# An attention recurrence ahead of a two-layer MLP: scores from zero-padded key blocks, and a second bank for y

## What was changed

The keys of a pair of heads come from memory as two blocks of 128 columns, one for each head, with zeros in the rows of the other head. Each score product then uses rows 0 to 111 of the array in place of 48 rows, and both write one bank. `b_ps` becomes a second bank for y, used by every other batch, and the wait ahead of a batch's first y product asks for one batch less. The mask is applied to both heads in one instruction. A load grows from 2304 to 2816 columns, VectorE's product over the keys from 512 to 1024, the room for staged weights falls from seven slots to five, and the splits of the last two weight slices move from the start into the first MLP tile. `dq_sb` goes; its product is made in place. The core of the diff:

```diff
-KN0 = KT0 + PAIRS * CHUNK
+KN0 = KT0 + HEADS * CHUNK
-W1STAGE = (X2SLOTS * KT * TOK - LCOLS) // WCOLS
+W1STAGE = (X2SLOTS * KT * TOK - LCOLS - (LCOLS - RN0)) // WCOLS
...
+        def keys_of(j, b):
+            return loaded(j, b, KT0, KN0).rearrange("p (a i t) -> p a i t", a=PAIRS, i=2)
...  banks
-            first, second, y = a_ps, b_ps, y_ps
+            first, y = a_ps, (y_ps, b_ps)[b % 2]
             if isinstance(j, int) and j == 0:
-                if u % 2:
-                    first, second = acc[0], acc[1]
-                if b % 2:
-                    y = acc[2]
+                first = (a_ps, acc[0])[u % 2]
+                y = (y_ps, b_ps, acc[1], acc[2])[b]
...  stream (sync queue)
             load(1, 1)
-            for f in range(W1STAGE + W1_DVE + 1, FT):
+            for f in range(W1STAGE + W1_DVE + 1, W1STAGE + W1_EARLY):
                 reload_w1(f)
             load(1, 2)
+            for f in range(W1STAGE + W1_EARLY, FT):
+                reload_w1(f)
             load(1, 3)
...  gpsimd, batch
-                if not is_start(n):
-                    pool.wait_ge(du, n)
-                nc.gpsimd.tensor_tensor(dq3, rn, knh, ALU.mult).then_inc(rk, 1)
+                nc.gpsimd.tensor_tensor(rn3, rn3, knh, ALU.mult).then_inc(rk, 1)
...  scalar, mish_tile
+                    late = W1STAGE + W1_EARLY + f // 2 - 1
+                    if is_start(j) and f >= 2 and late < FT:
+                        split_weights(late)
...
-            for f in range(12, FT):
+            for f in range(12, W1STAGE + W1_EARLY):
                 split_weights(f)
...  make_hats
-                nc.vector.tensor_tensor(kt, kt, pi_sb[:, :, :], ALU.mult).then_inc(hats, 1)
+                nc.vector.tensor_tensor(kt, kt, pi_sb[:, :, :].unsqueeze(2).broadcast_to([P, PAIRS, 2, CHUNK]),
+                                        ALU.mult).then_inc(hats, 1)
...  mask_scores
-                for i in range(2):
-                    op = nc.vector.tensor_tensor(at_sb[:, u % 2, i, :], banks(j, u)[0][i], mask[:, :], ALU.mult)
-                op.then_inc(masked, 1)
+                both = mask[:, :].unsqueeze(1).broadcast_to([P, 2, CHUNK])
+                nc.vector.tensor_tensor(at_sb[:, u % 2, :, :], banks(j, u)[0], both, ALU.mult).then_inc(masked, 1)
...  unit_first
-                    rows = slice(HPAD * i, HPAD * i + HD)
-                    op = nc.tensor.matmul(scores[i], kt[rows, :], rt[rows, :], start=True, stop=True)
+                    op = nc.tensor.matmul(scores[:, i, :], keys_of(j, b)[0:PROWS, p, i, :], rt[0:PROWS, :],
+                                          start=True, stop=True)
...  unit_last
-                if p == 0 and tile0 and b >= 2:
-                    pe.wait_ge(x_rest, b - 1)
                 if p == 0 and not tile0:
-                    pe.wait_ge(x_rest, BATCH * j + b)
+                    pe.wait_ge(x_rest, BATCH * j + b - 1)
```

More of the change, by code:

```diff
@@ L64, in build @@
         x2_sb = sb("x2_sb", [P, X2SLOTS, KT, TOK])
-        hidden = sb("hidden", [P, 5, TOK])
+        hidden = sb("hidden", [P, 4, TOK])
         n_sb = hidden[:, 0:2, :]
@@ L69, in build @@
         y_sb = sb("y_sb", [P, DM])
-        dq_sb = sb("dq_sb", [P, DM])
         dv_sb = sb("dv_sb", [P, DM])
@@ L93, in build @@
         x2_flat = x2_sb[:, :, :, :].rearrange("p a b c -> p (a b c)")
-        first_loads = [hidden[:, :, :].rearrange("p a b -> p (a b)")[:, 0:LCOLS],
-                       x2_flat[:, W1STAGE * WCOLS:W1STAGE * WCOLS + LCOLS]]
+        second_end = W1STAGE * WCOLS + LCOLS - RN0
+        first_loads = [(hidden[:, :, :].rearrange("p a b -> p (a b)"), x2_flat[:, W1STAGE * WCOLS:second_end]),
+                       (x2_flat[:, second_end:second_end + RN0],
+                        x2_flat[:, second_end + RN0:second_end + LCOLS])]
         w1_stage = x2_sb[:, :, :, :].rearrange("p a b c -> p (a b c)")
@@ L181, in at, with loaded @@
             return slice(j, j + 1) if isinstance(j, int) else bass.ds(j, 1)
-        def loaded(j, b):
+        def loaded(j, b, start, stop):
             if isinstance(j, int) and j == 0 and b >= 2:
-                return first_loads[b - 2]
-            return ring[:, b % 2, :]
+                by_key, by_value = first_loads[b - 2]
+                return by_key[:, start:stop] if stop <= RN0 else by_value[:, start - RN0:stop - RN0]
+            return ring[:, b % 2, start:stop]
+        def keys_of(j, b):
+            return loaded(j, b, KT0, KN0).rearrange("p (a i t) -> p a i t", a=PAIRS, i=2)
         def wait_loaded(eng, j, b):
             if isinstance(j, int) and j == 0:
-                eng.wait_ge(first_in[b - 2] if b >= 2 else ring_in[b], 16)
+                eng.wait_ge(first_in[b - 2] if b >= 2 else ring_in[b], 32 if b >= 2 else 16)
             else:
@@ L201, in banks @@
         def banks(j, u):
-            b, p = divmod(u, PAIRS)
-            first, second, y = a_ps, b_ps, y_ps
+            b = u // PAIRS
+            first, y = a_ps, (y_ps, b_ps)[b % 2]
             if isinstance(j, int) and j == 0:
-                if u % 2:
-                    first, second = acc[0], acc[1]
-                if b % 2:
-                    y = acc[2]
-            kv0 = CHUNK + 2 * HD * (u % 2)
-            return [first[:, 0:CHUNK], second[:, 0:CHUNK]], first[:, kv0:kv0 + 2 * HD], y
+                first = (a_ps, acc[0])[u % 2]
+                y = (y_ps, b_ps, acc[1], acc[2])[b]
+            kv0 = 2 * CHUNK + 2 * HD * (u % 2)
+            scores = first[:, 0:2 * CHUNK].rearrange("p (i t) -> p i t", i=2)
+            return scores, first[:, kv0:kv0 + 2 * HD], y
         def y_parts(j, b):
@@ L329, in stream @@
             for b in range(2):
-                sp.dma_start(first_loads[b], source[0, 2 + b]).then_inc(first_in[b], 16)
+                by_key, by_value = first_loads[b]
+                sp.dma_start(by_key, source[0, 2 + b, :, 0:RN0]).then_inc(first_in[b], 16)
+                sp.dma_start(by_value, source[0, 2 + b, :, RN0:LCOLS]).then_inc(first_in[b], 16)
             for f in range(2, W1STAGE):
@@ L411, in batch @@
                 n = BATCH * j + b
-                rn = loaded(j, b)[:, RN0:RN0 + DM].rearrange("p (h d) -> p h d", h=HEADS)
-                kn = loaded(j, b)[:, KN0:KN0 + PAIRS * P]
+                rn = loaded(j, b, RN0, VN0)
+                kn = loaded(j, b, KN0, RN0)
                 knh = kn.rearrange("p (h d) -> p h d", h=HEADS)[:, :, 0:HD]
-                dq3 = dq_sb[:, :].rearrange("p (h d) -> p h d", h=HEADS)
+                rn3 = rn.rearrange("p (h d) -> p h d", h=HEADS)
                 wait_loaded(pool, j, b)
@@ L428, in batch @@
                                         ALU.mult).then_inc(ktok, 1)
-                nc.gpsimd.tensor_tensor(dq_sb[:, :], dq_sb[:, :], u_sb[:, :], ALU.mult).then_inc(rku, 1)
+                nc.gpsimd.tensor_tensor(rn, rn, u_sb[:, :], ALU.mult).then_inc(rku, 1)
             def batch_end(j, b):
                 n = BATCH * j + b
-                vn = loaded(j, b)[:, VN0:VN0 + DM].rearrange("p (h d) -> p h d", h=HEADS)
+                vn = loaded(j, b, VN0, LCOLS).rearrange("p (h d) -> p h d", h=HEADS)
                 dv3 = dv_sb[:, :].rearrange("p (h d) -> p h d", h=HEADS)
@@ L708, in make_hats @@
                 wait_loaded(dve, j, b)
-                rt = loaded(j, b)[:, RT0:RT0 + PAIRS * CHUNK].rearrange("p (a t) -> p a t", a=PAIRS)
-                kt = loaded(j, b)[:, KT0:KT0 + PAIRS * CHUNK].rearrange("p (a t) -> p a t", a=PAIRS)
+                rt = loaded(j, b, RT0, KT0).rearrange("p (a t) -> p a t", a=PAIRS)
+                kt = keys_of(j, b)
                 nc.vector.tensor_tensor(rt, rt, pw_sb[:, :, 0:CHUNK], ALU.mult)
-                nc.vector.tensor_tensor(kt, kt, pi_sb[:, :, :], ALU.mult).then_inc(hats, 1)
+                nc.vector.tensor_tensor(kt, kt, pi_sb[:, :, :].unsqueeze(2).broadcast_to([P, PAIRS, 2, CHUNK]),
+                                        ALU.mult).then_inc(hats, 1)
             def diag_sum(j, b):
@@ L719, in diag_sum @@
                     dve.wait_ge(dv, n)
-                nc.vector.tensor_reduce(du_sb[:, :], dq_sb[:, :].rearrange("p (h d) -> p h d", h=HEADS),
+                nc.vector.tensor_reduce(du_sb[:, :], loaded(j, b, RN0, VN0).rearrange("p (h d) -> p h d", h=HEADS),
                                         AX.X, ALU.add).then_inc(du, 1)
@@ L952, in unit_first @@
                 scores, kv, _ = banks(j, u)
[L953 to L956, removed]
+                rt = loaded(j, b, RT0 + p * CHUNK, RT0 + (p + 1) * CHUNK)
+                kn = loaded(j, b, KN0 + p * P, KN0 + p * P + PROWS)
+                vn = loaded(j, b, VN0 + 2 * p * HD, VN0 + 2 * (p + 1) * HD)
                 if p == 0:
@@ L982, in unit_last @@
                 tile0 = isinstance(j, int) and j == 0
-                rt = loaded(j, b)[:, RT0 + p * CHUNK:RT0 + (p + 1) * CHUNK]
-                if p == 0 and tile0 and b >= 2:
-                    pe.wait_ge(x_rest, b - 1)
```

(13 more changed lines are left out.)

## The computation

```python
def _attn_ref(r, k, v, w, u):           # (batch 4, heads 8, seq 768, head_dim 48)
    state = zeros((B, H, D, D)); y = zeros_like(r)
    for t in range(S):
        kt, vt, rt = k[:, :, t], v[:, :, t], r[:, :, t]
        cur = einsum('bhd,bhe->bhde', u[None] * kt, vt)
        y[:, :, t] = einsum('bhd,bhde->bhe', rt, state + cur)
        state = w[None, :, :, None] * state + einsum('bhd,bhe->bhde', kt, vt)
    return y
def _moe_ref(x, w_in, w_out):           # 3072 tokens, 384 -> 2048 -> 384
    h = x @ w_in
    sp = where(h > 20.0, h, log1p(exp(minimum(h, 20.0))))
    return (h * tanh(sp)) @ w_out
def _moe2_ref(x, w_in, w_out):
    h = maximum(x @ w_in, 0.0)
    return h * h @ w_out
# reference: attention, then _moe_ref, then _moe2_ref; all fp32
```

## Baseline

| | |
|---|---|
| median of three runs | 1019.62 us |
| profiled execution | 1019.25 us, span 1017.5 us |
| TensorE busy | 970.7 us (95%), 4634 matmul instructions |
| VectorE, ScalarE, GpSimd busy | 563.2 us, 495.7 us, 169.0 us |
| TensorE busy in 0 to 30, 30 to 70 and 70 to 100 us | 22.10, 34.66, 27.19 us |
| TensorE busy in 200 to 300 us | 94.79 us |
| VectorE busy in 200 to 300 us | 66.45 us |
| TensorE busy in 600 to 1017 us | 414.40 us |
| HBM traffic | 41.09 MB read, 4.72 MB written |

### Profiler output for the unedited kernel

How to read it: one execution, slowest core, us unless ns; L and a number is a source line. 1 busy time by engine, 2 the same in 40 slices (tenths; PEclk the granted TensorE clock), 3 DMA queues, 4 the chain that set the end, 5 groups by cost and what they waited for, 6 DMA issues and landing times.

```text
span 1017.5 us, 13587 instructions
## 1 busy us (share of the span) xinstructions
PE 970.7 (95%) x4634; PEld 778.4 (77%) x4634; DVE 563.2 (55%) x1062; ACT 495.7 (49%) x717; POOL 169.0 (17%) x136
## 2 busy tenths in 40 slices
PE   6889999999999999999999999999999999999998
PEld 5667777777777777776777778888888888888887
DVE  7947667666756766666555657433434334334332
ACT  2256566566555655555667786233333232332323
POOL 6634311122212211111100155000000000000000
PEclk9999999999999999999999999999999999999999
DMA  7521011111111111111102031000000000000000
GB/s 302 201 64 63 16 67 59 47 46 46 46 46 46 46 46 46 46 46 47 47 1 93 25 100 32 1 1 31 0 8 23 0 31 0 0 31 0 32 1 31
DMA packets 9534, 46.19 MB, mean 45 GB/s; under 512 B 1184, under 2 KB 1312, under 8 KB 6432
## 3 DMA queue, kind: packets, MB, share of 16 engines
q1 hardware_dynamic: 9504, 45.82, 12.5%
HBM read 41.09 MB, written 4.72 MB: 45 GB/s over the span
## 4 chain that ended last, share of the span: by engine, by line
PE 85%; DVE 8%; issue 3%; ACT 2%; DMA 1%; POOL 0%; DVEq 0%; ACTq 0%; SPq 0%; POOLq 0%
PE acc L1028 23%; PE h L1015 13%; PE h L1017 12%; PE h L1016 12%; PE acc L1032 11%; PE y_ps L997 3%; PE a_ps L969 3%; PE a_ps L973 3%; PE y_ps L992 2%; DVE g_sb L783 1%; DVE x_sb L741 1%; DVE x_sb L738 1%; DVE at_sb L752 1%; ACT L533 1%; DVE hidden L799 1%
## 5 line engine op out<-in xcount | busy, mean ns | idle before, releaser
L1028 PE MATMUL acc<-g_sb,w_sb 128*128 128x512 f32 x1152 | 302.6, 397 | 3.1 <-DVE x_sb L847 2.8
L500 ACT ACTIVATE g_sb<-hidden 128x512 fp32r<-128x512 f32 x192 | 121.3, 632 | 317.8 <-PE acc L1032 284.3
L1028 PEld LDWEIGHTS acc<-g_sb,w_sb 128*128 128x128 f32 x1152 | 209.7, 188 | 47.8 <-DVE x_sb L847 3.8
L1015 PE MATMUL h<-x_sb,w_sb 128*128 (+1 forms) x576 | 234.8, 408 | 1.7 <-DVE hidden L799 0.9
L1017 PE MATMUL h<-x_sb,w_sb 128*128 (+1 forms) x576 | 227.4, 395 | 0.0
L1016 PE MATMUL h<-x_sb,w_sb 128*128 (+1 forms) x576 | 227.3, 395 | 0.0
L783 DVE TENSOR_TENSOR g_sb<-hidden,g_sb 128x512 fp32r<-128x512 f32 x192 | 134.9, 702 | 117.3 <-ACT g_sb L500 116.8
L1032 PE MATMUL acc<-g_sb,w_sb 128*128 128x512 f32 x576 | 162.8, 390 | 0.0
L817 DVE SCALAR_TENSOR_TENSOR hidden<-h,hidden 128x512 f32<-128x512 f32 x96 | 66.4, 691 | 117.9 <-ACT hidden L549 117.7
L1017 PEld LDWEIGHTS h<-x_sb,w_sb 128*128 128x128 f32 x576 | 109.7, 191 | 24.1
L1015 PEld LDWEIGHTS h<-x_sb,w_sb 128*128 128x128 f32 x576 | 109.9, 191 | 23.1 <-POOL w_sb L407 1.3
(11 more groups left out here) (116 smaller groups left out, 883.5 us busy)
## 6 DMA issues: line engine op xcount, KB each, us to landing
ring<-loads SPq DMA_DIRECT2D x22, 1152.0 KB, 5.1
x_sb<-weights SPq DMA_DIRECT2D x16, 384.0 KB, 6.1
ring<-weights SPq DMA_DIRECT2D x16, 384.0 KB, 3.0
out<-x_sb SPq DMA_DIRECT2D x5, 768.0 KB, 3.3
hidden<-loads SPq DMA_DIRECT2D x1, 1152.0 KB, 9.1
x_sb<-loads SPq DMA_DIRECT2D x1, 1152.0 KB, 11.2
out<-ring SPq DMA_DIRECT2D x3, 256.0 KB, 2.1
u_sb<-u_rows SPq DMA_DIRECT2D x1, 192.0 KB, 2.6
```

The lines of the kernel that those rows point to most:

```text
L500: nc.scalar.activation(g_sb[:, par, 0, :], q_sb[:, par, :], ACT.Copy).then_inc(g_round, 1)
L1015: nc.tensor.matmul(h_ps[i][:, :], wt[0], xs[0], start=k == 0, stop=False)
L1028: nc.tensor.matmul(acc[c][:, :], w_sb[:, part, f, DM + c * P:DM + (c + 1) * P], g_sb[:, i, 0, :], start=f == 0 and part == 0, stop=False)
```

## Forecast, written ahead of the run

TensorE, some 95% busy from 70 to 600 us, was taken as the bound: 1019.6 - 24 (y bank wait) + 1 (scores) + 3 (start) = 999.6; predicted 1000 us, between 994 and 1010.

## Measured

Change in run time: -3.6%.

| | before | after |
|---|---|---|
| median | 1019.7 us (4 runs) | 984.78 us (4 runs, 982.69 to 985.61) |
| profiled execution | 1019.25 us, span 1017.5 us | 984.53 us, span 982.8 us |

The ratio is 0.964, with a 95% interval of 0.9597 to 0.9682: 34.9 us less. A second set of five runs of the same kernel gave 985.08 us, ratio 0.9649 (0.9633 to 0.9666). The forecast was 1000 us with a range down to 994, so the direction was right and the gain was larger than the range allows.

A forecast was written before the change was run, and what follows sets the result against it.

The forecast's parts named there:

- The wait for the y bank: TensorE, first y product of a batch: a second bank removes 24.1 us in 19 waits, all on the path.
- some of the time may come back as other waits: TensorE: released time may return as waits for masks or the MLP's own chain, so 1000 us rather than 999.6.
- The price of the score products: TensorE's scores: 0.43 us per 48-row pair against 0.44 us for two full-array products, a loss booked as 1 us.
- The steady term: Score products at full clock: 0.01 us lost for each of some 80 units, under 1 us.
- The 48-row pairs seem to overlap: TensorE's scores before: pairs look overlapped, yet a pair takes 0.43 us, so full-array scores give little either way.
- way to a slower kernel: Overlap real, full-array pairs take twice 0.43 us: 84 units cost 36 us, 1035 us; chance 0.05 for over 1% slower.
- The start: Before the steady steps: larger tile 1 load, splits waiting for reloads, later rounding of x; 3 us lost in all.
- The loss that the forecast feared from the scores in the start: Score products at half clock: 0.15 us lost for each of 16 units, at most 2.4 us.
- The merged mask against the longer key product: VectorE, two thirds busy: the merged mask about pays for the longer key product, so nothing is counted.

## Review

### Why the prediction was too cautious

The kernel went from 1019.7 to 984.8 us, 34.9 us less, where 20 were forecast. The main causes are two. TensorE's wait for the y bank is gone (about 24 us), and TensorE no longer goes from full-array products to 48-row products and back in every attention unit (about 14 us). The start gave some of it back. The second cause is what the forecast missed.

**The wait for the y bank: right.** In the kernel before, a batch's first y product waited until VectorE had read the bank that the batch before it used. The forecast took these 24.1 us of waits as wholly on TensorE's path, with nothing behind them. With that wait put back alone in the kernel after, the time rose to 1010.06 us, by 25.3 us, with 23.5 us of such waits in the trace. The forecast also said that some of the time may come back as other waits, and it did: TensorE's other waits in 70 to 600 us grew from 6.0 to 11.0 us in all. In 200 to 300 us TensorE is busy for 99.10 of 100 us in the kernel after, against 94.79 before.

**The price of the score products: wrong, and this is the step that failed.** The forecast compared the time of a 48-row pair, 0.43 us, with that of two full-array products, 0.44 us, and booked a loss of 1 us in the sum (under 1 us in the steady steps; it put the start's share at 2.4 us at most). It took the time of the products alone and put what happens at their edges at nothing. With full-array scores but the old banks, wait and masks, the 17 batches between two fixed marks (about 100 and 500 us) took 408.3 us against 421.4 before: 0.19 us less for each of the 68 units in them, and by that rate 14 us over the whole (18 batches of 0.77 us, the one before the first mark counted with them). The steady term was therefore wrong by 15 us and had the wrong sign, about the 15 us by which the forecast missed.

The trace of before shows the gaps. The first score product came 0.32 us after the last product of the up projection, where full-array products follow each other after 0.23 us, and its weight load began only with it, not behind the product ahead. The way back cost a similar exposed load: from the state update to the down projection it took 0.22 us, and 0.13 with full-array scores. The rows behind the forecast's own show it too. The scores took 0.43 us in the chain before and 0.51 after, but the state update right behind them took 0.38 before and 0.20 after. Extra products put into the second MLP, where no attention runs, showed the price without anything else of the change: two full-array products cost 0.49 us a step, a 48-row pair 0.64 us, and two products on the same 48 rows 0.86 us. With one head's product alone cut from 112 to 48 rows the kernel took 1011.39 us, 26.6 us more.

The Trainium skill, page "TensorEngine Tiling (Array Packing)", section "Key Properties", says that changing the tiling mode drains TensorE. This case's traces agree in that every visit to 48 rows costs time: 0.29 us beyond its own streaming (0.09 us on the way in, 0.10 until the second instruction and 0.10 on the way out), and 0.36 us against the same products on all rows. That the gaps are a drain is the page's word; the runs show the gaps and the exposed loads.

**"The 48-row pairs seem to overlap": half right.** They do. A second pair behind the first added 17.4 us in 80 steps, 0.22 us each, half of what two full-array products stream in. The 0.43 us that the forecast read for a pair was 0.22 us of streaming plus about 0.2 us of exposed weight loads. The forecast's way to a slower kernel was that losing the overlap costs 0.43 us a unit. That was real in part: 0.22 us a unit were lost. But 0.36 to 0.39 us a unit came back, since the overlap was bought with the way into 48 rows and back for every pair.

**The start: right in kind, undersized.** The forecast gave it 3 us, for a larger load, later rounding of x and fewer staging slots for weights. The first product of the MLP starts at 61.26 us in place of 56.12, 5.1 us later. The weight reload that gates the third of the four roundings of x lands only at 53.7 us. With x rounded earlier and the first load of tile 1 issued ahead of the weight reloads, that product starts at 56.76 us and the kernel takes 979.8 us against 985.08. The loss that the forecast feared from the scores in the start, 0.15 us a unit, isn't seen where the chain passes them: scores and state update together took 1.34 us before and 1.20 after. By about 100 us the kernel after is only 2.5 us behind; two batches have ended in between, 1.3 and 1.0 us sooner than before.

**The merged mask against the longer key product: right.** The forecast counted nothing for VectorE. Two mask instructions in place of the merged one gave 986.03 us, about 1 us more than the kernel after. VectorE has room: 78.02 us busy of 100 in 200 to 300 us.

The sum as measured, from the profiled executions: 2.5 us lost up to 100 us, then 17 batches of 2.2 us saved (37.4 us), then 0.2 us lost to the end. That makes the 34.7 us between the spans of 1017.5 and 982.8 us. Of the 37.4 us, 13.1 came with the full-array scores and 24.3 with the second bank, its shorter wait and the merged mask; the wait put back alone cost 23.3 us there.

### What to carry to other kernels

Price a TensorE instruction from start to start, with the products on both sides of it, and look at whether its weight load lies ahead of it: the cost of a form that differs from its neighbours lies at its edges, and in a trace it can stand in the row of its neighbour. Here 48-row products paid it and 112-row products did not. Products on part of the rows can pay when several pairs follow each other (a further pair took 0.22 us here; two more full-array products would take 0.43 to 0.44, an estimate from their spacing), and lose when one pair stands alone between full-array products (0.64 against 0.49 us); zero rows in the operands were the cheaper way. Where a load's own buffer is free early, look at what stands ahead of it in the queue.

### What was not expected of the hardware

- Fewer rows can be slower: two 48-row products on the same rows took 0.86 us a step, and the same two on all 128 rows 0.49.
- Two 48-row products on different rows start within 10 ns of each other and do stream side by side; but the weight load of a full-array product behind them is not hidden (both start at 702.31 us in the run with one pair).
- In 56 to 61 us the granted clock was 0.50 in the kernel after and 1.00 before, and over 30 to 70 us it was 0.62 after, 0.87 in another execution of the same kernel, and 1.00 before. Yet the first MLP products were 0.43 us apart in both kernels, and about 0.23 us from 64 us on. So the spacing of products shows the two levels of the clock (1.2 and 2.4 GHz) in both, and that column missed the lower one in the kernel before. Whether the start would be faster if the clock rose earlier was not tried.
